# Attention pieces of 64 rows made 128 rows wide, and row scales made in two VectorE steps instead of three

**Profile.** How to read it: one execution, slowest core, us unless ns; L and a number is a source line. 1 busy time by engine, 2 the same in 40 slices (tenths; PEclk the granted TensorE clock), 3 DMA queues, 4 the chain that set the end, 5 groups by cost and what they waited for, 6 DMA issues and landing times.

```text
span 1152.1 us, 18040 instructions
## 1 busy us (share of the span) xinstructions
PE 1109.2 (96%) x5872; PEld 927.4 (80%) x5872; DVE 648.2 (56%) x1317; ACT 496.9 (43%) x912; POOL 575.7 (50%) x381
## 2 busy tenths in 40 slices
PE   5999999999799999999999998999989999999987
PEld 3888888887688888888888888988878888888876
DVE  6999999996464246236325635453354344333355
ACT  4777877786322232223233333333333243233343
POOL 4666656666344444444343437644344444444464
PEclk8999999999899999999999999999999999999999
DMA  5222222233323233333323234432232342242252
GB/s 121 66 52 49 59 64 54 48 92 84 109 85 108 83 109 95 96 99 92 106 85 110 83 110 138 128 110 92 91 127 91 99 138 91 93 144 92 92 171 67
DMA packets 188677, 110.11 MB, mean 96 GB/s; under 512 B 65888, under 2 KB 168288, under 8 KB 188512
## 3 DMA queue, kind: packets, MB, share of 16 engines
q1 hardware_dynamic: 186528, 105.42, 31.4%
q10 hardware_dynamic: 2112, 4.19, 1.0%
HBM read 104.86 MB, written 4.72 MB: 95 GB/s over the span
## 4 chain that ended last, share of the span: by engine, by line
PE 84%; ACT 5%; issue 4%; DVE 4%; SPq 1%; ACTq 0%; DVEq 0%; DMA 0%; POOL 0%; POOLq 0%
PE psum L424 27%; PE psum L425 26%; PE psum L426 26%; ACT prob L977 3%; PE psum L399 2%; PE psum L487 2%; PE psum L459 2%; DVE hid_l L893 1%; DVE hid_h L890 1%; ACT pT_h L953 1%; ACT qlast_h L939 1%; DVE prob L769 0%; ACT y L1079 0%; SPq L311 0%; DVE pT_l L760 0%
## 5 line engine op out<-in xcount | busy, mean ns | idle before, releaser
L1219 POOL TENSOR_TENSOR w_s<-w_stage,w_s 128x1024 fp32r<-128x1024 f32 (+1 forms) x140 | 403.6, 2884 | 460.3 <-ACT w_s L1037 460.3
L1037 ACT CAST w_s<-w_stage 128x1024 fp32r<-128x1024 f32 (+1 forms) x140 | 172.8, 1235 | 271.9 <-PE psum L426 267.1
L424 PE MATMUL psum<-xs,w_s 128*128 (+1 forms) x640 | 249.3, 389 | 0.3 <-issue 0.3
L425 PE MATMUL psum<-xs,w_s 128*128 (+1 forms) x640 | 249.1, 389 | 0.0
L426 PE MATMUL psum<-xs,w_s 128*128 (+1 forms) x640 | 249.1, 389 | 0.0
L1059 ACT ACTIVATE sig<-psum 128x512 f32<-128x512 f32 (+1 forms) x140 | 77.7, 555 | 281.4 <-PE psum L426 281.4
L886 DVE TENSOR_TENSOR hid<-psum,sig 128x512 f32<-128x512 f32 (+1 forms) x80 | 50.8, 635 | 192.8 <-ACT sig L1059 192.8
L880 DVE TENSOR_TENSOR gated<-psum,sig 128x512 f32<-128x512 f32 (+1 forms) x60 | 38.2, 637 | 206.1 <-ACT sig L1059 206.1
L424 PEld LDWEIGHTS psum<-xs,w_s 128*128 128x128 f32 x640 | 120.2, 188 | 25.3 <-issue 0.5
L426 PEld LDWEIGHTS psum<-xs,w_s 128*128 128x128 f32 x640 | 120.2, 188 | 25.1
L425 PEld LDWEIGHTS psum<-xs,w_s 128*128 128x128 f32 x640 | 120.1, 188 | 24.7
(11 more groups left out here) (110 smaller groups left out, 1869.5 us busy)
## 6 DMA issues: line engine op xcount, KB each, us to landing
w_stage<-in_moe_w_out_dram SPq DMA_DIRECT2D x140, 256.0 KB, 3.0
w_stage<-in_moe_w_in_dram SPq DMA_DIRECT2D x80, 256.0 KB, 2.7
w_stage<-in_moe_w_gate_dram SPq DMA_DIRECT2D x60, 256.0 KB, 3.0
w_stage<-in_moe_w_val_dram SPq DMA_DIRECT2D x60, 256.0 KB, 3.4
q_in<-in_q_dram SPq DMA_DIRECT2D x32, 128.0 KB, 2.4
k_in<-in_k_dram SPq DMA_DIRECT2D x32, 128.0 KB, 2.5
v_in<-in_v_dram SPq DMA_DIRECT2D x32, 128.0 KB, 2.4
out_dram<-y ACTq DMA_DIRECT2D x4, 1024.0 KB, 4.3
```

The costliest lines, as they stand in the source:

```text
L424: nc.tensor.matmul(dst, ah, bh, start=start, stop=False, skip_group_check=True)
L425: nc.tensor.matmul(dst, ah, bl, start=False, stop=False, skip_group_check=True)
L1037: nc.scalar.copy(w_h[:, slot, a:b], w_stage[slot][:, a:b]).then_inc(w_hi, 1)
L1219: nc.gpsimd.tensor_tensor(w_l[:, slot, a:b], w_stage[slot][:, a:b], w_h[:, slot, a:b], ALU.subtract).then_inc(w_split, 1)
```

**Timings so far.**

| | before |
|---|---|
| time, median of 3 runs | 1155.43 us |
| span of the profiled execution | 1152.1 us |
| PE busy (share of the span) | 1109.2 us (96%) |
| PE weight loads busy | 927.4 us (80%) |
| DVE busy | 648.2 us (56%) |
| ACT busy | 496.9 us (43%) |
| POOL busy | 575.7 us (50%) |
| PE busy in the stretch 105 to 132 us, 27 us of attention | 26.76 us |
| DVE busy in the same stretch | 24.91 us |
| ACT busy in the same stretch | 21.00 us |

**Task.**

```python
B, H, S, D = (4, 8, 576, 64)
scores = np.where(causal, -1000000000.0, scale * np.matmul(q, k.transpose(0, 1, 3, 2)))
a = np.exp(scores - scores.max(-1, keepdims=True))
a /= a.sum(-1, keepdims=True) + 1e-09
local = np.matmul(a, v)
q_p = phi(q)                       # where(x > 0, x, exp(x) - 1) + 1
mem_ret = np.einsum('bhsd,bhde->bhse', q_p, M_prev)
mem_norm = np.einsum('bhsd,bhd->bhs', q_p, z_prev)[..., None] + 1e-06
g = 1.0 / (1.0 + np.exp(-beta))[None, :, None, None]
attn = g * mem_ret / mem_norm + (1 - g) * local
# x: [2304, 512];  x = (silu(x @ w_gate) * (x @ w_val)) @ w_out, then h = x @ w_in,
# out = (h * sigmoid(1.702 h)) @ moe2_w_out
```

**Modification.** The last piece of 64 rows of q, k, phi and of the transposed probabilities is handled as 128 rows, of which 64 hold zeros; the zeros are set once at the start, and the probabilities of unit 0 get 64 more columns. The row scale was add, reciprocal, multiply; it becomes (sum + eps) times the reciprocal of the factor, then one reciprocal, for the row scales of softmax and for those of the memory. The steps of VectorE in a pair are also put in another order. The diff, cut to its core:

```diff
...
 QTILES = 4
 UNITS = 2 * QTILES + 1
 UNIT_W = [576] + [P * (QTILES - u // 2) for u in range(2 * QTILES)]
-UNIT_AT = [sum(UNIT_W[:u]) for u in range(UNITS)]
+UNIT_AT = [0] + [5 * P + sum(UNIT_W[1:u]) for u in range(1, UNITS)]
+PROB_W = 5 * P + sum(UNIT_W[1:])
 UNIT_BANK = [2] + [2, 3] * QTILES
 
 UNIT_BANK_FIRST = [2, 0, 1, 6, 7, 2, 3, 0, 1]
...
                       ring[:, at:at + 2 * n].rearrange("p (h q) -> p h q", h=2))]
             if which == 6:
                 c = slice(QTILES * KT_W, HEAD_W)
-                found.append((pT_h[0:ST, :, c], pT_l[0:ST, :, c],
-                              ring[0:ST, at + 2 * n:at + 2 * n + P].rearrange(
+                found.append((pT_h[:, :, c], pT_l[:, :, c],
+                              ring[:, at + 2 * n:at + 2 * n + P].rearrange(
                                   "p (h q) -> p h q", h=2)))
             return found
 
...
             def transposes(src, par, dst=tr):
 
                 for t in range(5):
-                    rows = P if t < 4 else ST
-                    tile = src[0:rows, par, t] if par is not None else src[0:rows, t]
+                    tile = src[:, par, t] if par is not None else src[:, t]
                     if par is not None:
                         tile = tile.rearrange("p h d -> p (h d)")
-                    last = nc.tensor.transpose(dst[:, t * P:t * P + rows], tile,
-                                               ident[0:rows, 0:rows])
+                    last = nc.tensor.transpose(dst[:, t * P:(t + 1) * P], tile, ident[:])
                 return last
 
             def tr_q(m, par):
...
                 else:
                     pe.wait_ge(p_split, START + m * T_UNITS - which)
                 for n, (u, j) in enumerate(blocks):
-                    rows = ST if j == 4 else P
                     at = T_BANK[which] * BANK + n * P
-                    src = prob[par][:, UNIT_AT[u] + j * P:UNIT_AT[u] + j * P + rows]
-                    last = nc.tensor.transpose(ring[0:rows, at:at + P], src, ident[:])
+                    src = prob[par][:, UNIT_AT[u] + j * P:UNIT_AT[u] + (j + 1) * P]
+                    last = nc.tensor.transpose(ring[:, at:at + P], src, ident[:])
                 last.then_inc(p_tr, 1)
 
             halves = ((0, 256), (256, S))
...
 
             def value_part(m, h, j):
 
-                rows = P if j < 4 else ST
                 needs = {0: 1 + h, 1: 3 + h, 2: 5, 3: 6, 4: 6}[j]
                 pe.wait_ge(p_split, START + m * T_UNITS + needs + 1)
                 if h == 0 and j == 0:
...
                     if a >= b:
                         continue
                     at = j * KT_W + (a if j < 4 else 0)
-                    last = three(o_acc[:, a:b], v_h[0:rows, j, h, :], v_l[0:rows, j, h, :],
-                                 pT_h[0:rows, h, at:at + b - a], pT_l[0:rows, h, at:at + b - a],
+                    last = three(o_acc[:, a:b], v_h[:, j, h, :], v_l[:, j, h, :],
+                                 pT_h[:, h, at:at + b - a], pT_l[:, h, at:at + b - a],
                                  False, h == 1 and ((b == 256 and j == 1) or j == 4))
                 if h == 1 and j == 4:
                     last.then_inc(o_done, 1)
...
             nc.vector.tensor_scalar(omg[:], g_tmp[:, 2], -1.0, 1.0, ALU.mult, ALU.add
                                     ).then_inc(g_step, 1)
             dve.wait_ge(g_step, 4)
+            nc.vector.reciprocal(g_tmp[:, 0], omg[:]).then_inc(g_step, 1)
             omg_b = omg_unit[:].rearrange("p (b f) u -> p b f u", f=FT)
             nc.vector.tensor_copy(g_pair[:].rearrange("p (b f) h -> p b (f h)", f=FT),
-                                  g_tmp[:, 2].unsqueeze(1).to_broadcast([P, B, H]))
-            omg_v = omg[:].rearrange("p (f h) -> p f h", h=2)
+                                  g_tmp[:, 1].unsqueeze(1).to_broadcast([P, B, H]))
+            dve.wait_ge(g_step, 5)
+            omg_v = g_tmp[:, 0].rearrange("p (f h) -> p f h", h=2)
             for i in range(QTILES):
                 nc.vector.tensor_copy(omg_b[:, :, :, 1 + 2 * i:3 + 2 * i],
                                       omg_v.unsqueeze(1).to_broadcast([P, B, FT, 2]))
...
                     nc.vector.tensor_reduce(norm[:, 0], phi_s[:].rearrange(
                         "p t (h d) -> p (t h) d", h=2), AX_X, ALU.add).then_inc(norm_step, 1)
                 elif step == 1:
-                    dve.wait_ge(norm_step, 3 * m + 1)
-                    nc.vector.tensor_scalar(norm[:, 1], norm[:, 0], 1e-6, None, ALU.add
-                                            ).then_inc(norm_step, 1)
-                elif step == 2:
-                    dve.wait_ge(norm_step, 3 * m + 2)
-                    nc.vector.reciprocal(norm[:, 2], norm[:, 1]).then_inc(norm_step, 1)
+                    dve.wait_ge(norm_step, 2 * m + 1)
+                    nc.vector.scalar_tensor_tensor(
+                        out=norm[:, 1].rearrange("p (t h) -> p t h", h=2),
+                        in0=norm[:, 0].rearrange("p (t h) -> p t h", h=2), scalar=1e-6,
+                        in1=g_pair[:, bass.ds(m, 1), :].to_broadcast([P, 5, 2]),
+                        op0=ALU.add, op1=ALU.mult).then_inc(norm_step, 1)
                 else:
-                    dve.wait_ge(norm_step, 3 * m + 3)
-                    nc.vector.tensor_tensor(
-                        phi_r[:].rearrange("p (t h) -> p t h", h=2),
-                        norm[:, 2].rearrange("p (t h) -> p t h", h=2),
-                        g_pair[:, bass.ds(m, 1), :].to_broadcast([P, 5, 2]), ALU.mult
-                    ).then_inc(phi_r_made, 1)
+                    dve.wait_ge(norm_step, 2 * m + 2)
+                    nc.vector.reciprocal(phi_r[:], norm[:, 1]).then_inc(phi_r_made, 1)
 
             def lo_q(m, par):
                 dve.wait_ge(q_hi, m + 1)
...
             def row_scale(m, group, step):
 
                 a, b = ROW_GROUPS[group]
-                done = 2 * (len(ROW_GROUPS) * m + group)
                 if step == 0:
                     dve.wait_ge(exped, m * UNITS + b)
-                    nc.vector.tensor_scalar(rowsum[:, 1, a:b], rowsum[:, 0, a:b], 1e-9, None,
-                                            ALU.add).then_inc(sum_step, 1)
-                elif step == 1:
-                    dve.wait_ge(sum_step, done + 1)
-                    nc.vector.reciprocal(rowsum[:, 2, a:b], rowsum[:, 1, a:b]
-                                         ).then_inc(sum_step, 1)
+                    nc.vector.scalar_tensor_tensor(
+                        out=rowsum[:, 1, a:b].unsqueeze(1), in0=rowsum[:, 0, a:b].unsqueeze(1),
+                        scalar=1e-9, in1=omg_unit[:, bass.ds(m, 1), a:b], op0=ALU.add,
+                        op1=ALU.mult).then_inc(sum_step, 1)
                 else:
-                    dve.wait_ge(sum_step, done + 2)
-                    nc.vector.tensor_tensor(
-                        rowscale[:, a:b].unsqueeze(1), rowsum[:, 2, a:b].unsqueeze(1),
-                        omg_unit[:, bass.ds(m, 1), a:b], ALU.mult).then_inc(sums_ready, 1)
+                    dve.wait_ge(sum_step, len(ROW_GROUPS) * m + group + 1)
+                    nc.vector.reciprocal(rowscale[:, a:b], rowsum[:, 1, a:b]
+                                         ).then_inc(sums_ready, 1)
 
             def pair(m, par, first=False, final=False):
 
...
 
                 max_unit(m, par, 0)
                 lo(1)
+                make_norm(m, 0)
                 lo(2)
-                make_norm(m, 0)
+                make_norm(m, 1)
                 max_unit(m, par, 1)
-                make_norm(m, 1)
+                make_norm(m, 2)
                 max_unit(m, par, 2)
-                make_norm(m, 2)
                 if not final:
                     lo_q(m + 1, 1 - par)
-                make_norm(m, 3)
                 lo(3)
                 row_scale(m, 0, 0)
                 max_unit(m, par, 3)
                 row_scale(m, 0, 1)
                 max_unit(m, par, 4)
-                row_scale(m, 0, 2)
                 lo(4)
+                row_scale(m, 1, 0)
                 max_unit(m, par, 5)
-                row_scale(m, 1, 0)
+                row_scale(m, 1, 1)
                 max_unit(m, par, 6)
-                row_scale(m, 1, 1)
                 lo(5)
-                row_scale(m, 1, 2)
+                row_scale(m, 2, 0)
                 if not final:
                     lo_k(m + 1, 1 - par)
+                row_scale(m, 2, 1)
                 max_unit(m, par, 7)
-                row_scale(m, 2, 0)
                 max_unit(m, par, 8)
-                row_scale(m, 2, 1)
+                row_scale(m, 3, 0)
                 lo(6)
-                row_scale(m, 2, 2)
-                for step in range(3):
-                    row_scale(m, 3, step)
+                row_scale(m, 3, 1)
                 if not final:
                     clip_phi(m + 1, 1 - par)
                     make_phi(m + 1, 1 - par)
...
         def _(pool):
 
```

(9 more changed lines are left out.)

**After the run.** The edit cost 1.7% of the run time.

The changed kernel takes 1175.62 us (median of 4 runs, 1172.67 to 1177.70) against 1155.61 us for the kernel before: 1.0172 times as long, 95% interval 1.0160 to 1.0185. The profiled execution spans 1174.0 us, 1.75 us less than the time of its launch. By the same difference the profiled launch of the kernel before took about 1153.9 us (an estimate from its span of 1152.1 us), 1.7 us under its median, so the two spans lie 21.9 us apart and the medians 20.0 us.

The account below looks back on a forecast made before the run. Attention was taken as bound by a loop of waits from TensorE through ScalarE and VectorE and back; minus 0.6 plus 0.4 us a pair, over 15 pairs minus 3 us, gave 1152 us, 80% range 1143 to 1161.

Parts of the forecast that it names:

- TensorE gains 0.6 us a pair from the wider pieces: TensorE in attention: q, phi and last value pieces at 128 rows lose weight-load waits and drains, 0.6 us a pair.
- left beside the loop: The k piece in attention: off the loop of waits, as TensorE waits for VectorE soon after; not in the 0.6 us.
- The zero columns cost less than the gaps that go: TensorE in attention: 64 more zero columns in a transpose cost less than the drain; no separate size given.
- The fused scales save little: VectorE in attention: five small steps a pair saved, about 0.08 us each where they overlap, mostly beside the loop.
- The new order costs 0.4 us a pair: VectorE, group 1: the scale step waits for exponentials ahead of unit 5's maximum, delaying both maxima and tile 0's scores, 0.4 us.
- some tenths more, or hide: VectorE before unit 7: the same shift in order could cost some tenths of a us more, or hide.
- The way to the other side that was named: Group 2 step waits 0.5 us more, value products wait for remainders: pair 0.3 us longer, 1160 us; slower overall 0.29.
- The expert stages are untouched: Expert stages, most of the kernel's time: the change leaves them as they were, with no term in the sum.

**Why the prediction was wrong.**

The main cause of the slowdown is the new order of VectorE's small row scale steps. The nine score units are scaled in four groups (0 to 3), and in the changed kernel the first steps of groups 1, 2 and 3 wait 0.99, 0.25 and 0.83 us in a pair for exponentials that ScalarE has not finished. They were placed ahead of maxima and remainders that needed nothing from these. VectorE ran its steps in the order of the program, so what stood behind them began only after them (the last probability remainders at 146.84 us, behind a step at 146.74 us), and TensorE waited in turn. The new order alone, in the old kernel, made it 22.5 us slower (1178.1 us); the old order in the changed kernel made that one 24.5 us faster (1151.1 us).

- **TensorE gains 0.6 us a pair from the wider pieces: right.** With the widening alone a pair took 15.82 us instead of 16.42 us, 0.59 us less. That run widened the k piece too, which the forecast had left beside the loop; the pieces were not taken apart. The gaps of 0.16 or 0.17 us ahead of the weight loads of these pieces are gone. The Trainium skill, on the page "TensorEngine Tiling (Array Packing)", section "Key Properties", states that changing the tiling mode drains TensorE; this trace agrees, with 0.17 us of "issue" ahead of a 64-row load and none inside the five wide transposes.
- **The zero columns cost less than the gaps that go: right** as a net of the two, by the same run.
- **The fused scales save little: right.** The kernel with widening, fused steps and the old order took 15.74 us a pair, against 15.82 us with the widening alone. It also kept the new places of the memory's scale steps, so those cost nothing that shows.
- **The new order costs 0.4 us a pair: this step failed.** It was mis-sized: in the changed kernel it cost 17.21 - 15.74 = 1.47 us a pair. The sum took in one of the three moved steps, that of group 1, and priced it by the 0.42 us of the maximum behind it. That step put back alone gave 0.52 us a pair (1167.9 us), so this term was about right by itself. The step of group 2 was left at "some tenths more, or hide", outside the sum; put back alone it gave 0.50 us a pair (1166.7 us).
- **Group 3's step was not seen at all, and it is the largest.** It was put ahead of the last probability remainders. In the old trace these ran right behind the maximum of unit 8, from 155.32 to 155.91 us, and TensorE took them up at 156.46 us without a wait. In the changed kernel the step waits 0.83 us for the exponential of unit 8, and TensorE then stood 0.80 us at the next value product. Put back alone, it gave 0.93 us a pair and 14.6 us in all (1161.0 us).
- **With 0.6 gained and 0.4 lost the forecast was 3 us faster; the terms as measured are 0.59 and 0.09 gained and 1.47 lost, or 0.79 us more a pair.** Over 14 pairs of the loop that is 11 us. The way to the other side that was named (the group 2 step, 0.3 us a pair longer, 1160 us) had the right kind of cause and a quarter of its size (4.6 of 20.0 us).
- **The expert stages are untouched: wrong at their start.** Their work is the same, but they began with a 3.56 us wait of TensorE where there was 0.33 us. The kernel with the widening alone has the same wait, so it is apart from the order of the scale steps; of the 8.3 us that its shorter pairs gave, its time keeps 0.8 us. The expert layers also took 874.7 us instead of 868.5 us, at a mean granted clock of 0.98 instead of 0.99, and that is not shown to come from the change.

**What to carry to other kernels.**

When a change moves a small instruction in an engine's queue, list what it waits for and what stands right behind it, at every place it was moved, and price each one: a 0.16 us step that waited 0.83 us held the queue for all of it. The wait seen ahead of a step is a first price only: 0.99, 0.25 and 0.83 us were seen, and the steps put back one at a time gave 0.52, 0.50 and 0.93 us a pair. Put a step that waits for a slower engine behind everything that is ready, unless somebody waits for that step. Two instructions in place of three were worth 0.09 us a pair here, and their order 1.47 us.

**What the hardware showed beside that.**

The wait at the first expert matmul takes back part of what the wider pieces gave. TensorE needs the last split pieces of its input there, which VectorE makes (`xs`) while GpSimd subtracts a weight tile (`w_s`). In the kernel before (timeline: start, duration, operation):

```profile
282.48 4.36 POOL L1219 TENSOR_TENSOR w_s<-w_stage,w_s 128x1536 fp32r<-128x1536 f32 x1 [2.48 <-ACT w_s L1037]
...
282.80 0.67 DVE L844 TENSOR_TENSOR xs<-x,xs 128x512 fp32r<-128x512 f32 x1
```

and in the kernel with the widening alone:

```profile
273.86 3.67 POOL L1219 TENSOR_TENSOR w_s<-w_stage,w_s 128x1536 fp32r<-128x1536 f32 x1 [2.49 <-ACT w_s L1034]
...
274.17 3.90 DVE L841 TENSOR_TENSOR xs<-x,xs 128x512 fp32r<-128x512 f32 x1
```

The same two instructions start 0.32 and 0.31 us apart. In the first, VectorE's takes 0.67 us and GpSimd's 4.36 us; in the second, GpSimd's takes 3.67 us and VectorE's lasts until 278.07 us, 0.5 us after GpSimd's end. Each time one of the two is held up; the nearest GpSimd subtraction before them took 3.48 us in both kernels. The Trainium skill's page "SBUF — State Buffer", section "Who interferes with whom", describes this as an exclusive lock on a port pair that a VectorE instruction with two SBUF inputs and a GpSimd instruction that reads SBUF both want; the lengths here agree with that. In both cases VectorE was still at the piece before, begun at 282.20 and 273.57 us, when GpSimd's instruction started 0.28 or 0.29 us later. So GpSimd's wait behind that piece agrees with the page's rule that issue order decides who blocks; why the next turn went to VectorE in the first case and to GpSimd in the second is not shown.

In all six profiles with the widened pieces VectorE was the one held up (the two last pieces took 4.50 or 4.51 us together); in the two without (the kernel before, and the order alone) it was not (1.27 and 1.28 us). What in the widening tips it was not found. The order of the scale steps doesn't: it was old in two of the six and wholly or partly new in the others.

The price goes on after the wait, though not all of it has this source. The changed kernel at its first expert matmul, and the stretches behind it (busy time of each engine with its instructions, then the granted clock, DMA share and GB/s):

```profile
299.31 0.47 PE L423 MATMUL psum<-xs,w_s 128*128 128x512 f32 x1 [3.56 <-issue]
```

```profile
300.00:301.00 1.00, 1.00 (x4) 0.74 (x3) 0.00 (x0) 0.00 (x0) 0.00 (x0) 0.50 0.89 264
...
303.00:304.00 1.00, 1.00 (x5) 0.78 (x5) 0.00 (x0) 0.00 (x0) 0.00 (x0) 0.82 0.00 0
304.00:306.00 2.00, 2.00 (x10) 1.64 (x9) 0.00 (x0) 0.00 (x0) 0.00 (x0) 1.00 0.00 0
```

After 3.56 us of idle time the granted clock fell to 0.50, which is 1.2 GHz of 2.4, for about 3.4 us, and came back to 1.00 as TensorE ran without a gap. The kernel before had full clock at its first expert matmul. The wait is booked under "issue", so the list of waits doesn't name VectorE for it; only the two engines' timelines side by side show that the last input piece ended at 299.21 us (294.70 plus 4.51), 0.10 us before the matmul.

The rest of what the expert layers took longer is matmul time at a lower granted clock, and most of it need not come from the change. From the first expert matmul to the end, before and after:

```profile
283.57:1152.10 868.53, 845.58 (x3990) 710.22 (x3990) 398.11 (x516) 282.26 (x329) 399.02 (x139) 0.99 0.34 104
```

```profile
299.31:1174.00 874.69, 851.62 (x3990) 714.96 (x3990) 397.33 (x516) 282.63 (x329) 396.07 (x138) 0.98 0.34 103
```

The same 3990 matmuls were busy 6.0 us longer, out of 6.2 us. Both kernels have short idle pauses of TensorE at the same points of these layers, but the clock behind a pause differed. About 560 us after the first expert matmul the kernel before kept 1.00 (first line), and the changed kernel had 0.55 (second line) and then 0.59 for 4 us each:

```profile
843.60:847.60 4.00, 4.00 (x19) 3.31 (x18) 0.49 (x1) 1.05 (x1) 1.01 (x1) 1.00 0.24 82
```

```profile
859.30:863.30 4.00, 2.79 (x7) 2.21 (x8) 2.88 (x4) 0.00 (x0) 0.61 (x1) 0.55 0.66 223
```

The clock also varies between executions of one kernel. In 23 executions the kernel before took 1153.7 to 1159.6 us; its mean granted clock was 0.989 or 0.994 in all that took under 1157 us and 0.984 in five of the six that took over 1159 us. The kernel with the order alone, which had no held-up piece at its first expert matmul, took 873.1 us from there (303.81 to 1176.9). So one profile of each kernel can't tell what the change itself costs in the expert layers behind that first wait, and this stays open.
